# A chain of attention over channels and two MLPs on one core: order of the set-up, of the phase border, and the engine of the leaky relu

## The edit

- Leaky relu moves from VectorE (`scalar_tensor_tensor`) to ScalarE (`Prelu` with alpha 0.01); for C12 it reads PSUM itself and takes the place of the plain copy.
- The border: step 7 of phase A has its own order and takes in its own `y_part`s; `turn_y` replaces `y_operands` and the first step of phase B and interleaves the making of the operands with the copies and sums of that step; the value side gets snapshot buffers of its own (`snap_xv`, `snap_u4v`, over `y_b12` and `y_b11`).
- The operands of the next tile are made in other steps of phase B.
- Tile 0: v is loaded and transposed before the last k and q chunks have been summed; weight sets are built one step ahead instead of two and count ready by halves; the low parts of w_out, w_out2, w_gate and w_val move from GpSimd to VectorE; three `W_block`s get PSUM banks of their own or other places.
- w_out2 is laid in SBUF with the channels of one block contiguous, loaded by 8 transfers instead of 1; out_sq and kq are laid out otherwise too. The loops over the chunks are unrolled.

```diff
...
+        y_t2 = here("y_t2", [BANK])
...
+
+        snap_u4v = at("snap_u4v", [BANK], F32, kept_at)
+        snap_xv = at("snap_xv", [BANK], F32, kept_at + 4 * BANK)
...
-        kq = at("kq", [KQ_SLOTS, CHUNK, 2 * C], F32, ring_at)
+        kq = at("kq", [KQ_SLOTS, 2, CHUNK, C], F32, ring_at)
...
+        W_BANK = [BANK_V, ACC + 3, BANK_V, ACC + 2] + [BANK_V] * (NA - 4)
...
+            for r in range(1, ROUNDS):
+                if r == ROUNDS - 2:
+                    load_v(0, 0)
+                    load_v(0, 1)
+                for slot in range(KQ_SLOTS):
+                    slot_free(r, slot)
+                    load_chunk(r, slot, CHUNK if r * KQ_SLOTS + slot < CHUNKS - 1 else NT - (CHUNKS - 1) * CHUNK)
...
             load_w_in(0)
-            load_v(0, 0)
-            load_v(0, 1)
             load_w_in(1)
             sp.dma_start(wo_raw[:, :, :], w_out.rearrange("(b p) c -> p b c", p=P)).then_inc(wo_in, 16)
-            sp.dma_start(w2_raw[:, :, :], w_out2.rearrange("(b p) c -> p b c", p=P)).then_inc(w2_in, 16)
+            for c in range(CB):
+                for a in range(DMAS):
+                    to, of = c * P + a * SQ, a * CB * SQ + c * SQ
+                    sp.dma_start(w2_raw[:, :, to:to + SQ],
+                                 w_out2[:, of:of + SQ].rearrange("(b p) x -> p b x", p=P)).then_inc(w2_in, 16)
...
-            def gv_low(s):
-                pool.wait_ge(gv_hi_done, s - NA + 1)
-                nc.gpsimd.tensor_tensor(slot_lo(s), slot_raw(s), slot_hi(s).bitcast(F32), ALU.subtract).then_inc(gv_built, 1)
-
-            for n in range(IN_EARLY + 2):
+            for n in range(len(IN_PIECES)):
                 w_in_low(n)
-            wo_low(0)
-            wo_low(1)
-            for p in range(NA):
-                if p + 2 < NA:
-                    wo_low(p + 2)
-                if p < 2:
-                    w_in_low(IN_EARLY + 2 + p)
-                else:
-                    if p == NA - 1:
-                        gv_sum(NA)
-                    w2_low(p - 2)
...
             def W_copy(s):
                 act.wait_ge(W_mm, s + 1)
                 if s >= RING:
-                    act.wait_ge(in_d, 2 * (s - RING + 1))
+                    set_used(act, s - RING)
                     act.wait_ge(slot_stored[s % RING], stores_of(s - RING))
                 if s == 0:
                     act.wait_ge(att_step, E_SCALE)
                 for c in range(CB):
-                    nc.scalar.activation(slot_raw(s)[:, 2 * c * P:2 * (c + 1) * P],
-                                         ps[:, BANK_V, 2 * c * P:2 * (c + 1) * P], ACT.Copy,
+                    nc.scalar.activation(slot_raw(s, 0)[:, 2 * c * P:2 * (c + 1) * P],
+                                         ps[:, W_BANK[s], 2 * c * P:2 * (c + 1) * P], ACT.Copy,
                                          scale=rsum[:, c:c + 1]).then_inc(W_copied, 1)
 
-            def W_high(s):
-                act.wait_ge(W_sums, 4 * (s + 1))
-                nc.scalar.activation(slot_hi(s), slot_raw(s), ACT.Copy).then_inc(W_hi_done, 1)
-
-            def gv_high(s):
-                act.wait_ge(gv_sums, 4 * (s - NA + 1))
-                nc.scalar.activation(slot_hi(s), slot_raw(s), ACT.Copy).then_inc(gv_hi_done, 1)
+            def W_high(s, h):
+                if h:
+                    act.wait_ge(W_sums, 4 * (s + 1))
+                else:
+                    act.wait_ge(W_copied, CB * (s + 1))
+                nc.scalar.activation(slot_hi(s, h), slot_raw(s, h), ACT.Copy).then_inc(W_hi_done, 1)
+
+            def gv_high(s, h):
+                if h:
+                    act.wait_ge(gv_sums, 4 * (s - NA + 1))
+                else:
+                    act.wait_ge(raw_in[s % RING], raws_of(s))
+                nc.scalar.activation(slot_hi(s, h), slot_raw(s, h), ACT.Copy).then_inc(gv_hi_done, 1)
...
-
-
...
+            def keep_xv(s, n):
+                nc.scalar.activation(snap_xv[:, 0:n], ps[:, BANK_V, 0:n], ACT.Copy).then_inc(x_kept, 1)
...
+            def keep_u4v(s, n):
+                nc.scalar.activation(snap_u4v[:, 0:n], ps[:, BANK_V, 0:n], ACT.Copy).then_inc(u4_kept, 1)
...
-            def keep_c12(i, p):
...
+            def leaky(i, p, b):
+                n, pair, s = half(i), pair_a(i, p), set_a(i, p)
+                g = g_f[:, pair % 2, b, 0:n]
+                if b == C12:
+                    act.wait_ge(in_a, 4 * (pair + 1))
+                    g_free(act, pair)
+                    h = ps[:, BANK_A, 0:n]
+                else:
+                    sum_of(act, b, s)
+                    h = g
+                nc.scalar.activation(g, h, ACT.Prelu, alpha=0.01).then_inc(leak, 1)
...
                 high(pair_b(i, j), b, half(i))
 
             def a_step(i, p):
-                s, n, bank, count = set_a(i, p), half(i), (in_a, BANK_A), 4 * pair_a(i, p)
+                s, n, q = set_a(i, p), half(i), 4 * pair_a(i, p)
+                first = i == 0
                 if p == 0 and i > 0:
                     high_b(i - 1, NB - 1, C12)
-                keep_x(s, bank, count, n)
+                act.wait_ge(in_a, q + 1)
+                if s > 0:
+                    act.wait_ge(c11_done, s)
+                keep_x(s, n)
+                if first and p + 1 < NA:
+                    W_high(p + 1, 0)
                 if p == 0 and i > 0:
                     high_b(i - 1, NB - 1, C21)
-                keep_u2(s, bank, count, n)
+                leaky(i, p, C11)
+                act.wait_ge(in_a, q + 2)
+                keep_u2(s, BANK_A, n)
                 high_a(i, p, C11)
-                keep_u4(s, bank, count, n)
-                if i == 0 and p + 2 < NA:
+                if first and p + 1 < NA:
+                    W_high(p + 1, 1)
+                if first and p in (1, 2):
+                    w_in_high(IN_EARLY + 1 + p)
+                if first and p >= 2:
+                    w2_high(p - 2)
+                if first and (p == 0 or 2 <= p < NA - 2):
...
+                act.wait_ge(in_a, q + 3)
+                if s > 0:
+                    act.wait_ge(c22_done, s)
+                keep_u4(s, n)
+                leaky(i, p, C22)
+                if first and p == 0:
+                    W_copy(3)
+                    nc.scalar.activation(unread[:, 1:2], ones[:, 0:1], ACT.Sigmoid)
+                if p < NA - 1:
+                    leaky(i, p, C12)
+                    high_a(i, p, C22)
+                    if first:
+                        wo_high(p)
+                    high_a(i, p, C12)
+                    leaky(i, p, C21)
+                    high_a(i, p, C21)
+                else:
+                    high_a(i, p, C22)
+                    leaky(i, p, C21)
+                    high_a(i, p, C21)
+                    leaky(i, p, C12)
+                    high_a(i, p, C12)
+                    if first:
+                        wo_high(p)
+                if first and p >= NA - 2:
+                    gv_high(p - (NA - 2) + NA, 0)
+                    gv_high(p - (NA - 2) + NA, 1)
...
+            def turn_y(i):
+                n, sg, sv = half(i), set_g(i, 0), set_v(i, 0)
+                q, qv = 4 * pair_b(i, 0), 4 * NB * i
+
+                def banked(c, t):
+                    act.wait_ge(y_out, 4 * i + 2 * t + c + 1)
+                    return ps[:, acc_bank(c, t), 0:n]
+
+                def y_high(m, source):
+                    nc.scalar.activation(y_hi[:, m, 0:n], source, ACT.Copy).then_inc(y_hi_done, 1)
+
+                y_high(B11, banked(0, 0))
+                nc.scalar.activation(y_b11[:, 0:n], banked(0, 0), ACT.Copy).then_inc(y_kept, 1)
+                y_high(B21, banked(1, 0))
+                nc.scalar.activation(y_b12[:, 0:n], banked(0, 1), ACT.Copy).then_inc(y_kept, 1)
+                act.wait_ge(y_step, 4 * i + 2)
+                y_high(T2, y_t2[:, 0:n])
+                act.wait_ge(in_a, q + 1)
+                act.wait_ge(c11_done, sg)
+                keep_x(sg, n)
+                act.wait_ge(y_step, 4 * i + 3)
+                y_high(T3, y_f[:, T3, 0:n])
+                act.wait_ge(in_v, qv + 1)
+                keep_xv(sv, n)
+                y_high(T1, y_f[:, T1, 0:n])
+                y_high(B22, banked(1, 1))
+                sigmoid(i, 0, C11)
+                act.wait_ge(in_a, q + 2)
+                keep_u2(sg, BANK_A, n)
+                act.wait_ge(y_step, 4 * i + 4)
+                y_high(T4, y_f[:, T4, 0:n])
+                act.wait_ge(in_v, qv + 2)
+                keep_u2(sv, BANK_V, n)
...
+                act.wait_ge(in_a, q + 3)
+                act.wait_ge(c22_done, sg)
+                keep_u4(sg, n)
+                act.wait_ge(in_v, qv + 3)
+                keep_u4v(sv, n)
+                sigmoid(i, 0, C22)
+                sigmoid(i, 0, C12)
+                high_b(i, 0, C11)
+                if i == 0:
+                    for h in range(2):
+                        gv_high(set_v(0, 1), h)
+                sigmoid(i, 0, C21)
```

(220 more changed lines are left out.)

470 lines of the change are left out of this document (211 added, 259 removed).

## What the kernel has to compute

```python
# q, k, v: (1, 6016, 256) f32; w_in (256, 2048), w_out (2048, 256)
# w_gate, w_val (256, 1536), w_out2 (1536, 256)
qn = q / (norm(q, axis=tokens) + 1e-6);  kn = k / (norm(k, axis=tokens) + 1e-6)
s = kn.T @ qn / tau                      # 256 x 256, a sum over all 6016 tokens
a = exp(s - max(s, -1));  a /= sum(a, -1) + 1e-9
x = v @ a                                # (6016, 256)
h = x @ w_in;  y = maximum(0.01 * h, h) @ w_out
gate = 1 / (1 + exp(-(y @ w_gate)));  val = y @ w_val
out = (gate * val) @ w_out2
```

## Baseline

| | |
|---|---|
| time, median of 3 runs | 1207.73 us (1204.54 to 1209.64) |
| time of the profiled execution | 1207.13 us |
| span of the profiled execution | 1205.3 us |
| granted TensorE clock, mean | 0.971 |
| TensorE matmul busy | 1123.2 us, 93% |
| TensorE weight load busy | 924.6 us, 77% |
| VectorE busy | 858.6 us, 71% |
| ScalarE busy | 632.4 us, 52% |
| GpSimd busy | 119.6 us, 10% |

### Its profile

One profiled execution on the slowest core, in us unless ns is written; L12 is line 12 of the kernel. 1 busy time (PEld: TensorE's weight loads), 2 busy tenths in 40 slices (PEclk: granted clock), 3 DMA queues, 4 the chain that ended last, 5 costly groups with the idle time before them and its releaser, 6 DMA issues.

```text
span 1205.3 us, 14761 instructions
## 1 busy us (share of the span) xinstructions
PE 1123.2 (93%) x4918; PEld 924.6 (77%) x4918; DVE 858.6 (71%) x1294; ACT 632.4 (52%) x1092; POOL 119.6 (10%) x111
## 2 busy tenths in 40 slices
PE   8869868899998999998999998999998999998997
PEld 7758756787886887886887886887886887886886
DVE  6878856778766668776668776768776768776665
ACT  7855545455445555445555445555445555445553
POOL 6533245440000000000000000000000000000000
PEclk9989978899999999999999998999998999998999
DMA  9932244363441333442333452333452333421431
GB/s 310 304 124 105 97 95 151 130 222 144 142 133 70 140 140 127 133 133 97 140 140 105 141 140 105 140 129 117 140 140 75 136 139 140 132 100 54 150 125 35
DMA packets 87383, 160.32 MB, mean 133 GB/s; under 512 B 52752, under 2 KB 71440, under 8 KB 71952
## 3 DMA queue, kind: packets, MB, share of 16 engines
q1 hardware_dynamic: 87312, 159.40, 39.9%
HBM read 132.25 MB, written 27.13 MB: 132 GB/s over the span
## 4 chain that ended last, share of the span: by engine, by line
PE 72%; DVE 14%; ACT 6%; issue 5%; POOL 1%; DMA 0%; SPq 0%; DVEq 0%; POOLq 0%; ACTq 0%
PE ps L979 24%; PE ps L981 23%; PE ps L980 23%; DVE g_lo L806 3%; DVE x_lo L740 2%; DVE g_f L832 2%; DVE g_f L823 1%; ACT g_hi L573 1%; ACT snap_u L564 1%; POOL kq_split L401 1%; PE ps L1009 1%; DVE g_sum L818 1%; ACT ring L515 1%; DVE g_f L844 1%; DVE y_lo L898 1%
## 5 line engine op out<-in xcount | busy, mean ns | idle before, releaser
L573 ACT ACTIVATE g_hi<-g_f 128x512 fp32r<-128x512 f32 (+1 forms) x336 | 207.2, 621 | 169.5 <-DVE g_f L832 87.8
L806 DVE TENSOR_TENSOR g_lo<-g_f,g_hi 128x512 fp32r<-128x512 f32 (+1 forms) x336 | 235.1, 709 | 64.9 <-ACT g_hi L573 57.7
L979 PE MATMUL ps<-y_hi,ring 128*128 128x512 f32 (+1 forms) x504 | 208.2, 413 | 42.0 <-ACT snap_x L558 19.6
L981 PE MATMUL ps<-y_lo,ring 128*128 128x512 f32 (+1 forms) x504 | 201.9, 401 | 0.0
L980 PE MATMUL ps<-y_hi,ring 128*128 128x512 f32 (+1 forms) x504 | 201.6, 400 | 0.0
L979 PEld LDWEIGHTS ps<-y_hi,ring 128*128 128x128 f32 x504 | 99.3, 197 | 79.2 <-ACT snap_x L558 22.3
L570 ACT ACTIVATE snap_u<-ps 128x512 f32<-128x512 f32 (+1 forms) x120 | 70.6, 588 | 165.4 <-PE ps L981 165.2
L979 PE MATMUL ps<-x_hi,ring 128*128 128x512 f32 (+1 forms) x336 | 132.8, 395 | 22.6 <-ACT snap_x L558 18.0
L832 DVE SCALAR_TENSOR_TENSOR g_f<-g_f 128x512 f32<-128x512 f32 (+1 forms) x192 | 133.4, 695 | 27.8 <-ACT g_f L579 22.7
L979 PE MATMUL ps<-g_hi,wo_hi 128*128 128x512 f32 (+1 forms) x384 | 149.0, 388 | 0.0
L980 PE MATMUL ps<-g_hi,wo_lo 128*128 128x512 f32 (+1 forms) x384 | 148.3, 386 | 0.0
(11 more groups left out here) (116 smaller groups left out, 1605.5 us busy)
## 6 DMA issues: line engine op xcount, KB each, us to landing
ring<-weight_sets SPq DMA_DIRECT2D x100, 1024.0 KB, 4.8
weight_sets<-ring SPq DMA_DIRECT2D x20, 1024.0 KB, 4.3
kq<-in_k_dram SPq DMA_DIRECT2D x23, 256.0 KB, 4.5
kq<-in_q_dram SPq DMA_DIRECT2D x23, 256.0 KB, 5.1
v_sq<-in_v_dram SPq DMA_DIRECT2D x40, 128.0 KB, 5.2
out_dram<-out_sq SPq DMA_DIRECT2D x40, 128.0 KB, 4.1
w_in_raw<-in_moe_w_in_dram SPq DMA_DIRECT2D x2, 1024.0 KB, 7.2
wo_raw<-in_moe_w_out_dram SPq DMA_DIRECT2D x1, 2048.0 KB, 13.7
```

Source lines behind the costliest of these rows:

```text
L573: nc.scalar.activation(g_hi[:, pair % 2, b, 0:n], g_f[:, pair % 2, b, 0:n], ACT.Copy).then_inc(hi_done, 1)
L806: nc.vector.tensor_tensor(g_lo[:, pair % 2, b, 0:n], g_f[:, pair % 2, b, 0:n], g_hi[:, pair % 2, b, 0:n].bitcast(F32), ALU.subtract).then_ ...
L979: nc.tensor.matmul(acc, w_h, x_h, start=start and m == 0, stop=False, skip_group_check=check)
L981: mm = nc.tensor.matmul(acc, w_h, x_l, start=False, stop=stop and m == last, skip_group_check=check)
```

## Forecast, written ahead of the run

TensorE was taken to set the time, with gains only where it stands still: borders and tile 0. From 1207.7 us, minus 24 and 15, plus 4, gave about 1172 us, range 1148 to 1196.

## Measured

Run time went down by 5.0%.

The changed kernel takes 1147.47 us (median of 4 runs, 1145.81 to 1149.43) beside 1208.46 us for the kernel before in the same comparison: ratio 0.9497, 95% interval 0.9475 to 0.9518, 61 us faster. The range given was 1148 to 1196 us with 1172 us as the likeliest, a gain of about 35 us; the direction was right and the size was not.

The account below looks back on a forecast made before the run.

Parts of the forecast that it names:

- six borders: Border between the phases: 4 of 6.7 us won at each, 6 x 4 = 24 us.
- the rest of tile 0: Tile 0: low parts leave GpSimd and weight sets are usable by halves; 15 us guessed as won.
- the set-up: Before the first x product: loading v ahead of the last k and q chunks may cost 4 us.
- the 6.7 us lost: Border slice of tile 1: 60 matmuls where 90 fit, clock 0.91, so 30 x 0.222 us lost.
- the chain of T1 and T2: Border: y12, T1, T2, high and low part of T2 stays, about as long as twelve matmuls.
- twelve matmuls: First step after the border: twelve matmuls can run ahead instead of nine.
- the 37.3 us of idle time: Mostly tile 0: 22.6 us idle ahead of x products, 8.6 us "issue" waits, 6.1 us for g_f.
- the waits named "issue": Tile 0: TensorE waits of 8.6 us, read as waiting for weight sets that GpSimd finishes.
- The wait of 6.1 us for the sum `g_f`: Tile 0: TensorE waits 6.1 us for this VectorE sum, named among the idle time to win.
- Leaky relu: mostly right: The move frees 133 us on VectorE and puts them on ScalarE, claimed to be off the path.
- The feared new wait for snap_u2: Counter-case, 48 first-phase steps: C11's leaky relu delays snap_u2 0.8 us each, 38 us, about 1211 us; slower 0.04.
- The contiguous w_out2: Loading of w2: the strided loads are worth nothing that shows.

## Afterwards

### Why the gain was larger than predicted

**The main cause.** The changed kernel is 61 us faster, 1147.5 against 1208.5 us. The largest single part is the order of ScalarE's copies and VectorE's sums at the border from phase A to phase B: with only that order undone the changed kernel took 1177.0 us, 29.5 us more. The next one is that GpSimd no longer makes the low parts of the w_gate and w_val sets in tile 0: with only that undone it took 1156.0 us, 8.5 us more in the median, and phase B of tile 0 went from 86.0 to 96.0 us. Leaky relu on ScalarE is worth 7.3 us (1154.8 us with it on VectorE). The sum of these three, each taken from the complete change, is 45 us; the rest was not run by itself.

The prediction's sum was 24 us for six borders, 15 us for the rest of tile 0, less 4 us for the set-up, 35 us in all. The set-up came out near its 4 us. The other two terms were both too small: the phases B of the five full tiles, put at 20 us (five borders), gave 33.1 us, and tile 0, put at 19 us (one border and the 15 us), gave 30.3 us.

**The first term that was too small: the border.** The mechanism was right. The prediction took 4 us of the 6.7 us lost at each of six borders, 24 us, and left the rest to the chain of T1 and T2 that stays. In fact each full tile's phase B became 6.0 to 7.2 us shorter, so nearly nothing of the loss was left. By the kernel with only the order of the copies and sums undone, that order gives 4.5 to 5.8 us in each full tile and 3.1 us in tile 0, 28.4 us by the traces. One reason given was wrong: twelve matmuls do not run ahead of the first wait. The tenth, the first of `p2` of the value set, writes the bank that VectorE's sum for the gate set has yet to read, and waits for that sum. Nine run ahead, as before; what is new is that snap_x and the sum come earlier on their engines, so the wait is 0.73 us instead of 3.5 us. The clock does not fall after it either. This is the place in tile 1 of the kernel before:

```profile
366.32 0.39 PE L981 MATMUL ps<-y_lo,ring 128*128 128x512 f32 x1
370.25 0.79 PE L979 MATMUL ps<-y_hi,ring 128*128 128x512 f32 x1 [3.54 <-ACT snap_x L558]
370.84 0.63 PE L980 MATMUL ps<-y_hi,ring 128*128 128x512 f32 x1
371.27 0.63 PE L981 MATMUL ps<-y_lo,ring 128*128 128x512 f32 x1
```

After this wait about seven matmuls start 0.43 us apart, at 1.2 GHz; after the short one in the changed kernel the next ones keep about 0.23 us, at 2.4 GHz.

**The second term that was too small: tile 0.** Beside its border, tile 0 was put at 15 us; with its border's 4 us, 19 us in all. It gave 30.3 us (10.4 in phase A, 19.9 in phase B). The 15 us was a guess, taken from the 37.3 us of idle time that the prediction named (22.6, 8.6 and 6.1 us), and two things were left out.
First, the prediction saw GpSimd only as a late supplier of weight sets, the waits named "issue". In fact its subtractions also stretched VectorE's own work. In the kernel before one such pair is plain: from 221.92 us GpSimd made a low part for 2.35 us, and from 221.98 us VectorE's `x_f<-x_b,x_f`, otherwise 0.68 us, took 2.85 us:

```profile
221.98 2.85 DVE L726 TENSOR_TENSOR x_f<-x_b,x_f 128x512 f32<-128x512 f32 x1
...
221.92 2.35 POOL L439 TENSOR_TENSOR ring<-ring_f,ring 128x1024 fp32r<-128x1024 f32 x1 [7.20 <-ACT ring L519]
```

Such excess was about 13 us in phase B of tile 0 before and nothing that counts after (stretches of over 0.3 us). That it costs time by itself was shown by adding, to the changed kernel, twelve GpSimd subtractions whose result nobody uses, ten of them in this phase: phase B of tile 0 grew by 12.6 us and the kernel took 1159.75 us, while memsets that kept GpSimd busy just as long (19.1 and 19.4 us in that phase) left it at 1147.8 us. The wait of 6.1 us for the sum `g_f` that the prediction quoted was largely this: two of its four waits, 2.8 us each, came when the sum itself was short (0.61 us) but stood behind a stretched operation, once behind the one above. With the low parts back on GpSimd 10.0 of the 19.9 us of this phase were lost again, with the border's order undone 3.1 us; the other 6.8 us, if the two add up, were not run by themselves.
The Trainium skill, page "SBUF — State Buffer", section "SBUF: two separate sides", says that VectorE and GpSimd share a pair of ports as an exclusive lock for a whole instruction, and that a VectorE operation with two SBUF inputs takes part in it only against a GpSimd operation that reads SBUF. The traces agree with it in four points: operations with two SBUF operands stretched, those with a PSUM operand did not, subtractions cost, memsets did not. In the pair above the stretched operation ended 0.56 us after GpSimd's, nearly its own whole length.
Second, the clock. In phase B of tile 0 idle time fell by 10.3 us (16.8 to 6.6), yet the phase became 19.9 us shorter; the other 9.6 us is busy time of the same matmuls, at a granted clock of 1.00 after and 0.87 before. The prediction saw the low clock at the border and counted it there, but not in tile 0. Over the kernel 27 of the 61 us are busy time, and by an estimate from the mean clocks (0.971 over 1205.3 us, 0.991 over 1144.7 us, so about 70 and 21 us at half speed) up to 25 us of it is the clock. It is no cause of its own: the slow matmuls stand behind the long waits, so each experiment's number above has its share of them.

**Steps not counted.** The full tiles' phases B won 33.1 us, of which the border order accounts for 25.3; the other 7.8 us (snapshots of the value side's own, the next tile's operands spread over more steps) is read from the table alone and was not tested. The same holds for phase A of tile 0: the trace before shows four waits of 0.92 us there, each while ScalarE works through three high parts of weights ahead of snap_x, and none at those steps after, but that this order is the cause was only argued. These four make only 3.7 us. In all, TensorE waited 18.0 us for snap_x in this phase before and not at all after, where it waits 11.2 us for other operations instead (4.7 us for snap_u2, 3.5 us for a low part of w_out, 2.4 us for a leaky relu, 0.6 us without a name). What was shown is that it is not the low parts of w_out and w_out2: with them back on GpSimd the kernel took 1147.3 us.

**Leaky relu: mostly right.** That it lies off the path in the steady steps of phase A is so: those phases took 446.2 us in sum before and 445.5 us after. But it is not free of effect. In the changed kernel with leaky relu back on VectorE each full phase A is 0.9 to 1.0 us longer, nearly all of it in one wait for the turning of the previous tile's output (1.7 in place of 0.9 us). In sum these phases took 450.1 us there: the rest of the change makes them 3.9 us longer than the 446.2 us before, and the move of leaky relu takes that back. The feared new wait for snap_u2, 0.8 us in each of 48 steps, did not come up in the steps of the full tiles. In tile 0 TensorE did wait for it, four times, 4.7 us in all, but 4.3 us of such waits stayed with leaky relu back on VectorE.

**Set-up.** Loading v ahead of the last k and q chunks was put at 4 us, and the set-up grew by 3.6 us, from 60.5 to 64.1 us; its waits for q chunks grew from 1.9 to 4.4 us. How close that is is partly luck: in the six traces of the experiments, which leave the set-up as it is, it took 62.1 to 64.8 us. The loops over chunks were unrolled in the same stretch, and the two were not told apart. The contiguous w_out2 was put at nothing; it was not run by itself.

### What to carry to other kernels

When GpSimd and VectorE both work in a stretch, compare the duration of VectorE's SBUF-only operations there with the same operations elsewhere; if they stretch, GpSimd's share of the work costs more than the waits on its results, and moving it to VectorE can leave VectorE less busy, not more. When a border makes TensorE wait, write down which copy and which sum the first blocked matmul needs, and put those two first in their engines' queues, ahead of operands that are needed later. And count a wait of some microseconds with the slow matmuls behind it: here they were up to 25 of the 61 us gained.

### What the runs showed of the hardware

- A VectorE operation on two SBUF operands (0.62 us) took 2.0 us beside a GpSimd subtraction of 1024 columns that shares no data with it; one with a PSUM operand kept its 0.61 us. GpSimd memsets of the same total length did nothing.
- On GpSimd the subtraction of 1024 columns took 1.9 to 2.4 us, a memset of 1024 columns 0.96 us.
- A wait of 0.73 us left TensorE at 2.4 GHz (about 0.23 us from one matmul to the next); one of 3.54 us was followed by about seven at 1.2 GHz (0.43 us), one of 3.79 us by about six.
- On tiles of 512 columns in SBUF `Prelu` on ScalarE took 0.633 us in the mean, VectorE's `scalar_tensor_tensor` 0.692 us. Read from PSUM, `Prelu` took 0.595 us and the plain copy that it replaced 0.598 us.
